# First row of maxima by matmuls, first maxima over four banks, first clusters and second weights at another place

### What does this kernel compute?

```python
q_n, k_n, c_n = ...  # rows divided by their norms
q_assign = np.argmax(np.einsum('bhsd,hcd->bhsc', q_n, c_n), axis=-1)
k_assign = np.argmax(np.einsum('bhsd,hcd->bhsc', k_n, c_n), axis=-1)
mask = q_assign[:, :, :, None] == k_assign[:, :, None, :]
scores = scale * np.matmul(q, k.transpose(0, 1, 3, 2))
scores = np.where(mask, scores, -1000000000.0)
scores = scores - np.max(scores, axis=-1, keepdims=True)
attn = np.exp(scores)
attn = attn / (np.sum(attn, axis=-1, keepdims=True) + 1e-09)
out = np.matmul(attn, v)
...
h = x @ w_in                    # 1536 x 512 @ 512 x 2048
g = P(h) / (Q(h) + 1e-6)        # P cubic in h, Q = 1 + |b0||h| + |b1|h^2
x = g @ w_out
# then soft routing to 8 experts of 4 slots each, two layers each
```

### What does the change do?

- The first cluster matmuls take their own bank and wait for the two copies of raw data and for the centroid operand; the centroid transpose and its two copies stand ahead of the last residuals. The keys' and queries' raw copies come ahead of the last two high parts.
- The second half of the first one-hot rows is copied by ScalarE, which also issues two of the four DMAs.
- The first twelve maxima go through four banks instead of two.
- The first row of negated maxima (pair 0, first half) is no longer transposed, copied and sent by DMA: six matmuls with one output row each put it on the partitions 96 and 32 of a bank, and VectorE and ScalarE copy it into `ops`.
- Keeping the first four split weights and loading the second four stands in SyncE's queue in step -1, ahead of the second pair's one-hot rows, instead of at step 0.

```diff
         def clbank(r, h):
-            return zbank if r <= 1 and h == 1 else misc
+            return zbank if r <= 1 and h == 1 else mbank[0] if r == 0 else misc
...
+        rowbank = sbank[2]
+        def maxbank(m, idx):
+            if m == 0 and idx < NHM:
+                return (mbank[0], mbank[1], obank, zbank)[idx % 4]
+            return mbank[(NMAX * m + idx) % 2]
+        def rows_in(i, h):
+            return 32 * (i // OPR + (0 if i % OPR == 0 and h == 0 else 1))
...
# SyncE
-                    if s >= 0:
+                    if s >= 1:
                         sp.wait_ge(wl_done, WS * (s + 1))
                         for e in range(WS * s, WS * (s + 1)):
                             keep_split(sp, e)
...
-                    if s >= 0 and WS * (s + 1) < NHALF:
+                    if s >= 1 and WS * (s + 1) < NHALF:
                         for e in range(WS * (s + 1), WS * (s + 2)):
                             load_raw(sp, e)
...
                     if s == -1:
                         load_kq(2)
+                        sp.wait_ge(wl_done, WS)
+                        for e in range(WS):
+                            keep_split(sp, e)
+                        for e in range(WS, 2 * WS):
+                            load_raw(sp, e)
...
                         spread(Q1, 64, 80, ohT[0:16, :], r, 0, sig)
-                        spread(Q1, 0, 16, ohT[16:32, :], r, 1, sig)
                         spread(K1, 64, 80, ohT[32:48, :], r, 0, sig)
-                        spread(K1, 0, 16, ohT[48:64, :], r, 1, sig)
+                        if r >= 1:
+                            spread(Q1, 0, 16, ohT[16:32, :], r, 1, sig)
+                            spread(K1, 0, 16, ohT[48:64, :], r, 1, sig)
...
# TensorE
                 def cluster_item(r, h):
-                    if r == 0 and h == 0:
-                        pe.wait_ge(cent_step, 1)
-                        pe.transpose(zbank[:, 0:P], cent[:, :, :], ident[:, :]).then_inc(centT_ready, 1)
-                        pe.wait_ge(cbd_set, 1)
-                    if h == 0:
+                    if r == 0:
+                        pe.wait_ge(raw_copied, h + 1)
+                        if h == 0:
+                            pe.wait_ge(cbd_set, 1)
+                    elif h == 0:
                         pe.wait_ge(lo_ready, 4 * (r + 1))
...
                 def nat_item(r):
                     pe.wait_ge(cl_taken, 2 * (r + 1))
+                    if r == 0:
+                        pe.wait_ge(lo_ready, 4)
...
-                    if n >= 2:
+                    if m == 0 and idx < NHM:
+                        if idx >= 4:
+                            pe.wait_ge(mx_taken, idx - 3)
+                    else:
                         pe.wait_ge(mx_taken, n - 1)
-                    if m == 0 and idx == NHM + 1:
-                        pe.wait_ge(mT_taken, 1)
...
-                    pe.matmul(mbank[n % 2][:, 0:HALF], ...
+                    pe.matmul(maxbank(m, idx)[:, 0:HALF], ...
...
                 def m_item(m, half):
                     pe.wait_ge(negm_ready, 2 * m + half + 1)
+                    if m == 0 and half == 0:
+                        pe.wait_ge(lo_ready, 8)
+                        for j in range(TH):
+                            for head, row in ((0, 96), (1, 32)):
+                                last = pe.matmul(rowbank[row:row + 1, j * P:(j + 1) * P], negm[:, 0, head * TH + j:head * TH + j + 1],
+                                                 ident[:, :], start=True, stop=True)
+                        last.then_inc(mT_ready, 1)
+                        return
...
# TensorE, scores()
                     if kt == 0 and head == 0:
-                        pe.wait_ge(dist_m[i % OPR][h], 32 * (i // OPR + 1))
+                        if i == 0 and h == 0:
+                            pe.wait_ge(mT_taken, 1)
+                            pe.wait_ge(row_set, 1)
+                        else:
+                            pe.wait_ge(dist_m[i % OPR][h], rows_in(i, h))
...
+                            if s == -2 and u == 3:
+                                pe.wait_ge(cent_step, 1)
+                                pe.transpose(zbank[:, 0:P], cent[:, :, :], ident[:, :]).then_inc(centT_ready, 1)
...
# ScalarE
+                def evac_first_raw(n):
+                    def to_raw(n):
+                        act.wait_ge(raw_ready, n + 1)
+                        return act.copy(raw[:, n // 2, n % 2 * HALF:(n % 2 + 1) * HALF], rawbank(0, n)[:, 0:HALF])
+                    if n < 2:
+                        to_raw(n)
+                    elif n == 2:
+                        to_raw(2).then_inc(raw_copied, 1)
+                        to_raw(3).then_inc(raw_copied, 1)
+                    act.copy(hi[:, 0, n // 2, n % 2 * HALF:(n % 2 + 1) * HALF], rawbank(0, n)[:, 0:HALF]).then_inc(hi_ready, 1)
...
+                def evac_first_oh():
+                    act.wait_ge(ohT_ready, 2)
+                    act.activation(ohT[:, HALF:S], ohbank(0, 1)[0:64, 0:HALF], ACT.Identity, bias=ohs[:, 1:2],
+                                   scale=ohs[:, 0:1]).then_inc(ohT_taken, 1)
+                    act.wait_ge(ohT_taken, 2)
+                    act.wait_ge(filled, NFILL)
+                    act.dma_start(ops[0:16, 0, 1, Q1, :].bitcast(F32), ohT[16:32, :].bitcast(F32)).then_inc(dist_oh[0], 16)
+                    act.dma_start(ops[0:16, 0, 1, K1, :].bitcast(F32), ohT[48:64, :].bitcast(F32)).then_inc(dist_oh[0], 16)
...
                         if s == -1 and u == 8:
                             act.wait_ge(filled, NFILL)
-                            send_m(act, 0, 0)
+                            act.wait_ge(mT_ready, 1)
+                            act.copy(ops[32:33, 0, 1, Q2, 0:HALF], rowbank[32:33, 0:HALF]).then_inc(row_set, 1)
...
# VectorE
-                for n in range(4):
+                for n in range(2):
                     lo_part(0, n // 2, n % 2)
                 dve.wait_ge(centT_ready, 1)
...
                 dve.sem_inc(cbd_set, 1)
+                for n in range(2, 4):
+                    lo_part(0, n // 2, n % 2)
...
                 def evac_m(m, half):
                     dve.wait_ge(mT_ready, 2 * m + half + 1)
+                    if m == 0 and half == 0:
+                        dve.wait_ge(filled, NFILL)
+                        dve.tensor_copy(ops[96:97, 0, 0, Q2, 0:HALF], rowbank[96:97, 0:HALF]).then_inc(mT_taken, 1)
+                        return
```

More of the change, by code:

```diff
@@ L273, in clustered_attention_rational_ffn_soft_moe @@
         mx_ready, mx_taken, negm_ready = sem("mx_ready"), sem("mx_taken"), sem("negm_ready")
-        mT_ready, mT_taken = sem("mT_ready"), sem("mT_taken")
+        mT_ready, mT_taken, row_set = sem("mT_ready"), sem("mT_taken"), sem("row_set")
+        raw_copied = sem("raw_copied")
         s_ready, exp_done, pv_done, psum_added = sem("s_ready"), sem("exp_done"), sem("pv_done"), sem("psum_added")
@@ L1041, in max_tile @@
                         pe.wait_ge(dist_oh[m % OPR], 64 * (m // OPR + 1))
-                    if n >= 2:
+                    if m == 0 and idx < NHM:
+                        if idx >= 4:
+                            pe.wait_ge(mx_taken, idx - 3)
+                    else:
                         pe.wait_ge(mx_taken, n - 1)
-                    if m == 0 and idx == NHM + 1:
-                        pe.wait_ge(mT_taken, 1)
-                    elif m >= 1 and idx == (1 if m == 1 else 3):
+                    if m >= 1 and idx == (1 if m == 1 else 3):
                         pe.wait_ge(mT_taken, 2 * m)
@@ L1053, in max_tile @@
                     t, h = half * TH + rest // 2, rest % 2
-                    pe.matmul(mbank[n % 2][:, 0:HALF], ops[:, m % OPR, head, Q1, t * P:(t + 1) * P],
+                    pe.matmul(maxbank(m, idx)[:, 0:HALF], ops[:, m % OPR, head, Q1, t * P:(t + 1) * P],
                               ops[:, m % OPR, head, K1, h * HALF:(h + 1) * HALF], start=True, stop=True).then_inc(mx_ready, 1)
@@ L1211, in _ @@
                             v_ = prep_place(s, u)
-                            if 1 <= v_ < 5:
+                            if s == -2 and u == 10:
+                                evac_first_oh()
+                            if s == -2 and 1 <= u < 5:
+                                evac_first_raw(u - 1)
+                            elif 1 <= v_ < 5:
                                 evac_raw(r, (v_ - 1) // 2, (v_ - 1) % 2)
@@ L1336, in max_part @@
                     half, rest = divmod(idx, NHM)
-                    dve.tensor_reduce(pmax[:, half, rest // 2, rest % 2:rest % 2 + 1], mbank[n % 2][:, 0:HALF], AX.X,
+                    dve.tensor_reduce(pmax[:, half, rest // 2, rest % 2:rest % 2 + 1], maxbank(m, idx)[:, 0:HALF], AX.X,
                                       ALU.max).then_inc(mx_taken, 1)
@@ L1347, in evac_m @@
                     dve.wait_ge(mT_ready, 2 * m + half + 1)
-                    if m >= 1:
```

(9 more changed lines are left out.)

### Where does the old version spend its time?

One profiled execution on the slowest core, in us unless ns is written; L12 is line 12 of the kernel. 1 busy time (PEld: TensorE's weight loads), 2 busy tenths in 40 slices (PEclk: granted clock), 3 DMA queues, 4 the chain that ended last, 5 costly groups with the idle time before them and its releaser, 6 DMA issues.

```text
span 626.8 us, 8491 instructions
## 1 busy us (share of the span) xinstructions
PE 577.2 (92%) x2893; PEld 386.6 (62%) x2893; DVE 458.9 (73%) x788; ACT 354.1 (56%) x644; POOL 191.1 (30%) x140
## 2 busy tenths in 40 slices
PE   4589589999999999998999999999999999987993
PEld 2345255655565555545788887888888888863321
DVE  4656287677767677676999999999999999954003
ACT  5324357666666765666666666666666666631202
POOL 8715376968686879800000000000000000000000
PEclk9859799999999999999999999999999999998998
DMA  8785939896969585081577776765555755496985
GB/s 181 189 190 133 306 72 308 219 290 209 255 208 241 180 217 206 3 325 79 205 297 291 286 287 248 299 235 202 198 184 215 291 192 196 173 363 252 372 317 201
DMA packets 74986, 142.79 MB, mean 228 GB/s; under 512 B 31840, under 2 KB 42176, under 8 KB 68800
## 3 DMA queue, kind: packets, MB, share of 16 engines
q1 hardware_dynamic: 73208, 141.83, 68.8%
q10 hardware_dynamic: 1736, 0.43, 0.4%
HBM read 101.81 MB, written 19.92 MB: 194 GB/s over the span
## 4 chain that ended last, share of the span: by engine, by line
PE 64%; DVE 18%; DMA 4%; ACT 4%; SPq 3%; issue 3%; POOL 2%; POOLq 0%; DVEq 0%; ACTq 0%
PE bank L808 13%; PE bank L795 13%; PE bank L1077 10%; PE bank L1091 9%; PE bank L1054 5%; PE bank L1019 2%; DVE hd L754 2%; DVE gh L748 2%; DVE hd L751 2%; PE bank L474 2%; DVE gl L757 2%; DVE hw L731 2%; DMA wea<-in_moe_w_dram 2%; POOL psm L943 2%; PE bank L1005 2%
## 5 line engine op out<-in xcount | busy, mean ns | idle before, releaser
L1337 DVE TENSOR_REDUCE pmax<-bank 128x1 f32<-128x384 f32 x192 | 103.3, 553 | 57.1 <-PE bank L1054 57.0
L795 PE MATMUL bank<-xhl,wr 128*128 128x512 f32 x576 | 138.4, 390 | 0.0
L795 PEld LDWEIGHTS bank<-xhl,wr 128*128 128x128 f32 x576 | 107.8, 188 | 23.5 <-DMA wr<-w_kept_dram 0.6
L1181 ACT ACTIVATE pr<-bank 128x384 f32<-128x384 f32 x192 | 90.9, 495 | 52.0 <-PE bank L1077 48.6
L808 PE MATMUL bank<-wr,gh 128*128 128x512 f32 x384 | 118.3, 389 | 0.0
L943 POOL TENSOR_TENSOR psm<-pr,psm 128x768 f32<-128x768 f32 x56 | 102.4, 1829 | 25.7 <-ACT pr L1181 24.6
L1077 PE MATMUL bank<-ops 128*128 128x384 f32 x384 | 106.9, 365 | 1.1 <-DMA ops<-mrow 1.1
L1091 PE MATMUL bank<-pr,vn 128*64 128x384 f32 x384 | 83.6, 515 | 7.2 <-ACT ou L1187 7.2
L1077 PEld LDWEIGHTS bank<-ops 128*128 128x128 f32 x384 | 64.9, 191 | 30.5 <-ACT pr L1181 15.0
L808 PEld LDWEIGHTS bank<-wr,gh 128*128 128x128 f32 x384 | 72.1, 188 | 14.8
L808 PE MATMUL bank<-wr,gl 128*128 128x512 f32 x192 | 75.1, 391 | 4.5 <-DVE gl L757 2.9
(11 more groups left out here) (158 smaller groups left out, 687.0 us busy)
## 6 DMA issues: line engine op xcount, KB each, us to landing
wr<-w_kept_dram SPq DMA_DIRECT2D x48, 1024.0 KB, 4.8
w_kept_dram<-wsplit SPq DMA_DIRECT2D x32, 512.0 KB, 4.8
wea<-in_moe_w_dram SPq DMA_DIRECT2D x32, 512.0 KB, 6.1
ops<-hi SPq DMA_DIRECT2D x48, 192.0 KB, 4.6
wec<-in_moe_w_dram SPq DMA_DIRECT2D x16, 512.0 KB, 5.7
wraw<-in_moe_w_in_dram SPq DMA_DIRECT2D x16, 256.0 KB, 4.3
wraw<-in_moe_w_out_dram SPq DMA_DIRECT2D x16, 256.0 KB, 4.3
web<-in_moe_w_dram SPq DMA_DIRECT2D x8, 512.0 KB, 6.9
```

The lines of the kernel that those rows point to most:

```text
L795: last = pe.matmul(hbank[n % HB][:, :], wr[:, n % WR, 0, w_, kd * P:(kd + 1) * P], xhl[:, c, x_, kd, :], start=(i_ == 0), stop=(i_ == len( ...
L1181: act.activation(pr[:, n % PR, head, :], sbank[e % SR][:, 0:HALF], ACT.Exp, scale=SCALE).then_inc(exp_done, 1)
L1337: dve.tensor_reduce(pmax[:, half, rest // 2, rest % 2:rest % 2 + 1], mbank[n % 2][:, 0:HALF], AX.X, ALU.max).then_inc(mx_taken, 1)
```

### How long did it take before?

| | |
|---|---|
| measured time, median of 3 (lowest, highest) | 628.57 us (625.38, 628.82) |
| the profiled execution's own time | 628.58 us |
| its span | 626.8 us |
| PE busy | 577.2 us (92%) |
| DVE busy | 458.9 us (73%) |
| ACT busy | 354.1 us (56%) |
| POOL busy | 191.1 us (30%) |
| PE in 0 to 25, 25 to 42, 42 to 62, 62 to 72, 72 to 100 us | 10.64, 13.47, 18.61, 2.76, 26.17 us |
| granted clock there, as a share of full | 1.00, 0.53, 0.89, 0.74, 0.97 |
| DMA share there | 0.78, 1.04, 0.48, 1.03, 0.64 |
| PE in 100 to 300 us | 196.30 us |

### What was predicted before the run?

TensorE bounds the middle, but cross-engine wait chains ahead of it and a first-pair hole bound where the change acts; 7.7 + 1.3 + 1.8 + 1.9 - 0.8 = 11.9 us, less 0.9 us, gave 617.5 us, range 613.5 to 623 us.

### Faster or slower?

Faster: a run takes 1.6% less time than it did.

The kernel after takes 618.79 us (median of 4, 617.57 to 619.95) against 628.07 us before (median of 4, 625.38 to 628.82): a ratio of 0.9839, 95% interval 0.9802 to 0.9876. The profiled execution has a span of 617.2 us, 9.6 us less than the 626.8 us of before.

A forecast was written before the change was run, and what follows sets the result against it.

The forecast's parts named there:

- the wait for the second weights: In a hole of the first pair: asking some 15 us or more sooner saves all 7.2 us of TensorE's idle time.
- The clock behind the hole: Just after the first pair's hole: matmuls there ran at the lower granted clock, about 0.5 us to gain.
- The first cluster matmul: At the start: it waited for the centroid operand behind four residuals; moving two (0.56 us each) behind it gains 1.3 us.
- The one-hot rows: At the start: half their copy on ScalarE and two of four issues in its queue gain together 1.8 us.
- The halved copy: At the start: moving the second half of the one-hot copy to ScalarE saves half of 1.31 us.
- The halved issues: At the start: moving two of four one-hot issues to ScalarE's queue saves half of 2.40 us.
- Four banks: In the first twelve maxima: six VectorE waits for TensorE, 0.32 us per two tiles, go, gaining 1.9 us.
- The matmul row: Ahead of the first scores: six small matmuls in place of one transpose add an estimated 1.1 us.
- a dropped wait: Ahead of the first scores: a later maximum no longer waits for the row's copy, giving back 0.3 us.
- the row's transfer was not what the first scores waited for: At the first scores, 42.32 us: TensorE was in its own chain of maxima and clusters.
- The 0.9 us taken off for weight traffic: 3 MB of weight traffic now comes just ahead of the second pair's one-hot rows and second row of maxima: 0.9 us lost.
- The gain did reach the end: After the changed parts: what follows is bound by TensorE, so the gain should reach the end.

### Why was the prediction right, and where a step missed?

The prediction was 617.5 us, within 613.5 to 623 us, and 618.79 us was measured; a saving of 11.1 us was forecast and 9.3 us came by the medians, 9.6 us by the spans.

**The main cause is the wait for the second weights.** In the kernel before, SyncE asked for the second four weight slices at 63.07 us, behind all else in its queue; ScalarE's rounding waited 8.66 us for them, the output copy stood behind it, and TensorE was idle 7.24 us. With only that request (and the keeping of the first four, which stands ahead of it) moved, the kernel took 619.18 us against 629.32 us (0.9858, interval 0.9804 to 0.9912); with everything of the change but that, it took 626.73 us (0.9967, interval 0.9932 to 1.0002). The prediction had this as its largest term, 7.2 us, with the request 15 us or more sooner; it came 20.7 us sooner (at 42.41 us), and the hole went whole. The stretch between 57.53 us and the write of x at 86.94 us of the kernel before shortens by 8.7 us in the kernel after, and so it does with only the weights moved, with the first row sent by DMA and with two banks; with the weights put back it shortens by 0.26 us.

**The clock behind the hole was mis-sized.** It was put at 0.5 us. Of the 8.72 us won between 57.53 us and the x write at 86.94 us of the kernel before, 7.3 us are the hole and 1.4 us the matmuls behind it: the first four took 1.55 us at a granted clock of 0.50 (1.2 GHz) and now take 0.87 us at 1.00. The kernel before with only the weights moved shows the same 8.75 us.

**The start came out near its size, but one of its steps gave nothing.** The first cluster matmul no longer waits behind two of the residuals: it came 1.59 us sooner (1.3 us forecast; 0.15 us of it is inputs that came sooner in this execution). The one-hot rows were put at 1.8 us, by half of their copy on ScalarE and half of their issues in its queue, and the first maximum came another 1.24 us sooner. The halved copy gave none of that: from its start on VectorE to SyncE's first issue 1.40 us pass in both kernels (19.65 to 21.05 us, 17.74 to 19.14 us), because ScalarE's half began at 18.38 us, 0.64 us after VectorE's, when TensorE's transposes for it came. The halved issues gave 0.92 us (from SyncE's first issue to the first maximum 4.14 us before, 3.22 us after). The other 0.3 us is six small transposes of the clusters that took 0.59 us instead of 0.90 us, as they also did with only the weights moved, so it is not the change's. The Trainium skill, "DMA: Bandwidth & Descriptors", section "Issuing engines are not separate DMA queues", says that transfers started by ScalarE and by SyncE run on the same DMA engines and that issuing on both saves only the issue time. The trace agrees: from the end of the last issue to the first maximum 1.74 us pass before and 1.81 us after.

**Four banks gave 1.3 us, not 1.9 us.** The forecast counted six waits of VectorE for TensorE, 0.32 us each. The stretch from the first maximum to its row took 8.66 us before and 7.34 us after. The gaps of 0.32 us did go (eleven reductions in 5.20 us), but as the maxima began sooner, VectorE still had residuals of the second pair to do, and its first reduction started 1.19 us behind the first matmul, where it had been 0.45 us. With two banks put back the stretch took 8.92 us.

**The matmul row was a loss, and larger than forecast.** Placing the first row of negated maxima by six small matmuls in place of a transpose and two transfers was put at 1.1 us, less 0.3 us for a dropped wait. Between the row's maxima and the next maximum matmul lie 1.60 us after (29.70 to 31.30 us) and 0.25 us before (33.85 to 34.10 us): 1.35 us, and from there to the first scores both take 8.2 us, so the dropped wait gave nothing back. That the row's transfer was not what the first scores waited for was right: with the row transposed and sent by DMA again the kernel took 616.69 us, with the first scores at 38.41 us instead of 39.54 us.

**The 0.9 us taken off for weight traffic was paid, but mostly in other ways.** By the traces 0.7 us went at the second row of negated maxima: its first issue from ScalarE took 1.36 us instead of 0.68 us, and a raw copy and transposes stood behind it. It did so too with the weights at their old place, so it is not their traffic. Another 0.8 us went near 107 us, where TensorE waited 0.72 us for a later row of maxima. That the weight traffic holds up the second pair's one-hot rows shows where these two losses don't hide it: with only the weights moved, the second pair's first maximum began after an idle 1.68 us, 3.7 us after the end of its rows' issues, and these rows took 3.7 us from issue to landing against 2.1 us before (medians of four). The trace names no releaser of that wait, so the cause is read from the landing times.

**The gain did reach the end, but for one transfer.** From 132.86 us of the kernel before on, the kernel after keeps its 10.0 us up to the last expert weights (599.19 against 589.18 us). There TensorE waited 1.03 us for the transfer of expert weights where it had waited 0.52 us, which takes 0.5 us; 0.1 us comes back behind it, and the writes of the result start 9.6 us sooner. In sum 2.10 + 7.3 + 1.4 - 0.8 - 0.4 = 9.6 us.

**How much of the start's 2.8 us is left at the end is not settled.** By single traces little is. With the weights put back, the rest of the change was 2.27 us ahead at the first scores, 1.33 us at the x write of 86.94 us, and 0.36 us at that of 285.86 us; in the kernel after it adds 1.15 us to what the weights alone give (10.00 against 8.85 us at 285.86 us). By the medians it is 2.6 us with the weights put back (626.73 against 629.32 us, and the interval reaches to nothing), and 0.4 us on top of the weights alone (618.79 against 619.18 us, with spreads of 2.4 and 3.6 us). Waits for single transfers differ between these kernels and blur the comparison. The one near 107 us was 0.72 us after, 0.8 us with the weights put back, 0.3 us with the weights alone, and none before, with the row by DMA, or with two banks. Why it landed late in some and not in others stays open. Single traces move further behind that: with the weights alone the lead of 8.85 us at 285.86 us is 7.0 us at the expert product that began at 595.73 us before, and 9.2 us by the spans.

### What carries over to other kernels?

Look for a short hole inside a busy stretch and follow it through the in-order queues: here an off-path load, asked for late, stopped an engine on which the output copy stood behind it, and five lines that ask sooner gave nine tenths of the gain by the traces (8.85 of 10.00 us at 285.86 us). Count the lower granted clock behind a hole as part of it; it was a fifth of the hole's own length. Before replacing a DMA by matmuls and copies to shorten its way, see whether its landing ends any wait; if TensorE's own chain is longer, the matmuls only lengthen that.

### What did the runs show of the hardware that was not expected?

The first issue of a row of maxima from ScalarE took twice as long as the next ones. Where the first row was already sent from there, the pair of first issues took 2.0 to 2.2 us and each later one 0.68 us; where the first row went by matmuls, the first issue was that of the second row and took 1.36, 1.36 and 1.35 us in three kernels, at a place where work stood behind it. The timeline of the kernel before, and then of the kernel after:

```profile
34.85 2.21 ACTq L351 DMA_DIRECT2D ops<-mrow  x2
...
53.06 0.68 ACTq L351 DMA_DIRECT2D ops<-mrow  x1
...
53.78 0.67 ACTq L351 DMA_DIRECT2D ops<-mrow  x1
```

```profile
50.28 1.36 ACTq L364 DMA_DIRECT2D ops<-mrow  x1
...
51.68 0.68 ACTq L364 DMA_DIRECT2D ops<-mrow  x1
```

It was not ScalarE's first issue of all in the kernel after: two of the one-hot rows had gone from there at 19.07 and 19.73 us, in 0.63 and 0.82 us. What makes the first one of the maxima slow was not tried. The granted clock of the start also differs between executions: full speed came back at about 38 us in the kernel before with only the weights moved and at about 46 us in the kernel before, with the same work ahead of it, and was worth about 1 us at the first scores (1.50 us sooner, 0.53 us of it inputs that came sooner); that lead was lost at the next wait for a transfer.
